# Hash sums of an attention kernel: four rounded products per half, or one float32 product of the raw queries and keys

## The edit

The eight fp32r products of the hash become two float32 products, whose operands are the raw queries (upper 64 partitions of a new tile) and the raw keys (lower 64), loaded by two more transfers for each head. The two products write the two halves of the output partitions, as the value products do. They stand in slot 1, directly behind the value chunk, and wait for the loaded tile and for the eviction of the bank, no longer for rounded parts and remainders. The keys are scaled in place and rounded by ScalarE (two more passes for each head there), and their remainder is taken by GpSimd in slot 3, where the rounding of the keys in slot 0 and VectorE's remainder fall away. Both evictions of a head's output are made in slot 0, the signs are taken in slot 2, and VectorE's statistics come behind its copy. At the start the rounding of the projection goes, and the loads are ordered anew. The named constant BURST is 1, so the value chunks stand where they did.

```diff
     PENALTY = float(2 ** 40)
     PAIR_ROW = pair_row(BITS)
     LAG_NORM, LAG_T, LAG_PV, LAG_OUT = GROUP, TILES, 2 * TILES, 3 * TILES
-    HASH = 3
+    BURST = 1
     BIT_ROWS = 64
...
-    proj_raw = sb("proj_raw", [P, 3, P])
-    proj_high = sb("proj_high", [P, 3, P], F32R)
-    proj_first = sb("proj_first", [P, P], F32R)
-    proj_head = sb("proj_head", [P, 3 * BIT_ROWS], F32R)
-    proj_low = sb("proj_low", [P, 3 * BIT_ROWS], F32R)
-    proj_both = sb("proj_both", [P, 3 * BIT_ROWS], F32R)
-    proj_under = sb("proj_under", [P, 3 * BIT_ROWS], F32R)
+    proj_sides = sb("proj_sides", [P, BIT_ROWS])
+    proj_pairs = sb("proj_pairs", [D, BIT_ROWS])
...
+        def load_both(h, n):
+
+            sp.dma_start(both_raw[n][0:D, :], q_t[h][0:D, :]).then_inc(both_loaded[n], 16)
+            sp.dma_start(both_raw[n][D:P, :], k_t[h][D:P, :]).then_inc(both_loaded[n], 16)
...
             sp.wait_ge(q_low, h - 1)
             sp.wait_ge(k_low, h - 1)
+            sp.wait_ge(bits_summed, h - 1)
+            load_both(h, n)
             load_queries(h, n)
...
         load_queries(0, 0)
-        sp.dma_start(proj_raw[:, :], proj).then_inc(proj_loaded, 16)
         load_keys(0, 0)
+        sp.dma_start(proj_sides[0:D, :], proj[0:D, 0, 0:BIT_ROWS]).then_inc(proj_loaded, 16)
+        sp.dma_start(proj_sides[D:P, :], proj[D:P, 1, 0:BIT_ROWS]).then_inc(proj_loaded, 16)
+        sp.dma_start(proj_pairs[:, :], proj[0:D, 2, 0:BIT_ROWS]).then_inc(proj_loaded, 16)
+        load_both(0, 0)
+        load_both(1, 1)
         load_queries(1, 1)
         load_keys(1, 1)
         load_values(0, 0)
         load_values(1, 1)
+        sp.wait_ge(first_bits_summed, 1)
...
-        def round_keys(pair, h, n, free):
-            pool.wait_ge(k_loaded[n], 16 * pair + 16)
-            if not free:
-                pool.wait_ge(scores_ready, TILES * h - TILES)
-            gate(3)
-            nc.gpsimd.tensor_scalar(k_main[n][:, :], k_raw[n][:, :], SCALE, 1.0,
-                                    ALU.mult, ALU.mult).then_inc(k_high, 1)
-
         def cut_queries(h, n):
 
             pool.wait_ge(q_high, h + 1)
             nc.gpsimd.tensor_tensor(q_main[n][0:D, :], q_raw[n][0:D, :], q_main[n][0:D, :].bitcast(F32),
                                     ALU.subtract).then_inc(q_low, 1)
+
+        def cut_keys(h, n, done):
+
+            if done is not None:
+                pool.wait_ge(normalised, done)
+                gate(3)
+            pool.wait_ge(k_high, h + 1)
+            nc.gpsimd.tensor_tensor(k_mask[n][D:P, :], k_raw[n][D:P, :], k_main[n][D:P, :].bitcast(F32),
+                                    ALU.subtract).then_inc(k_low, 1)
+            pool.wait_ge(k_low, h + 1)
+            gate(3)
...
@@ -393,9 +405,9 @@
                 h = 2 * pair + n
                 more = not (last and n == 1)
                 if i == 0 and more:
-                    round_keys(pair + n, h + 1, 1 - n, begun == 0 and n == 0)
-                if i == 1 and more:
                     cut_queries(h + 1, 1 - n)
+                if i == 3 and more:
+                    cut_keys(h + 1, 1 - n, SLOTS * pair + (s - LAG_NORM) if begun or n else None)
                 if begun or s >= LAG_NORM:
                     normalise(pair, s, not begun and s == LAG_NORM)
...
+        def scale_keys(pair, n):
+            act.wait_ge(k_loaded[n], 16 * pair + 16)
+            nc.scalar.activation(k_raw[n][:, :], k_raw[n][:, :], ACT.Copy, scale=SCALE).then_inc(k_scaled, 1)
+
+        def round_keys(h, n):
+            act.wait_ge(k_scaled, h)
+            high_of(k_main[n][:, :], k_raw[n][:, :]).then_inc(k_high, 1)
...
                 if bringing:
                     bring_first(pair, s, 2 * begun)
                 exponentials(pair, s, bringing)
-                if i == 0 and not (last and n == 1):
-                    round_queries(pair + n, 1 - n)
-                if i < 2 and SLOTS * begun + s >= LAG_OUT:
-                    evict(pair, s, begun)
+                if i == TILES - 2 and not last:
+                    scale_keys(pair + 1, n)
+                if i == TILES - 1 and not last:
+                    round_queries(pair + 1, n)
+                if i == 2 and not (last and n == 1):
+                    round_keys(2 * pair + n + 1, 1 - n)
+                if i == 0 and SLOTS * begun + s >= LAG_OUT:
+                    for j in two:
+                        evict(pair, s, j, begun)
...
+        scale_keys(0, 1)
+        round_queries(0, 1)
...
@@ -603,28 +623,12 @@
         nc.vector.memset(credit[:, 5:6], 0.0).then_inc(dve_zeros, 1)
         dve.wait_ge(dve_zeros, 1)
         nc.vector.memset(bit_scale[D // 2:D, :], 2 * PENALTY)
-        nc.vector.memset(bit_scale[D + D // 2:P, :], 2 * PENALTY)
-
-        dve.wait_ge(proj_loaded, 16)
-        nc.vector.tensor_copy(proj_high[:, :, :], proj_raw[:, :, :]).then_inc(proj_rounded, 1)
-        mid = slice(BIT_ROWS, 2 * BIT_ROWS)
-        nc.vector.tensor_copy(proj_head[:, mid], proj_raw[:, 0, 0:BIT_ROWS])
-        nc.vector.tensor_copy(proj_both[0:D, mid], proj_raw[0:D, 1, 0:BIT_ROWS])
-        nc.vector.tensor_copy(proj_under[D:P, mid], proj_raw[D:P, 1, 0:BIT_ROWS])
-        dve.wait_ge(proj_rounded, 1)
-        for side, part in ((0, proj_low), (1, proj_both)):
-            nc.vector.tensor_tensor(part[D:P, mid], proj_raw[D:P, side, 0:BIT_ROWS],
-                                    proj_high[D:P, side, 0:BIT_ROWS].bitcast(F32), ALU.subtract)
-        nc.vector.tensor_tensor(proj_first[D:P, :], proj_raw[D:P, 2, :], proj_high[D:P, 2, :].bitcast(F32),
-                                ALU.subtract).then_inc(dve_consts, 1)
+        nc.vector.memset(bit_scale[D + D // 2:P, :], 2 * PENALTY).then_inc(dve_consts, 1)
+        dve.wait_ge(dve_consts, 1)
+
         dve.wait_ge(q_high, 1)
         nc.vector.tensor_tensor(q_main[0][0:D, :], q_raw[0][0:D, :], q_main[0][0:D, :].bitcast(F32),
                                 ALU.subtract).then_inc(q_low, 1)
-
-        def cut_keys(h, n):
-            dve.wait_ge(k_high, h + 1)
-            nc.vector.scalar_tensor_tensor(k_mask[n][D:P, :], k_raw[n][D:P, :], SCALE, k_main[n][D:P, :].bitcast(F32),
-                                           ALU.mult, ALU.subtract).then_inc(k_low, 1)
...
@@ -673,17 +677,17 @@
                 h = 2 * pair + n
                 more = not (last and n == 1)
                 maximum(pair, s)
+                if begun or s >= LAG_T:
+                    bring_second(pair, s, 2 * begun)
                 if s % GROUP == 0 and (begun or s):
                     statistics(pair, s)
-                if begun or s >= LAG_T:
-                    bring_second(pair, s, 2 * begun)
-                if i == 1 and more:
-                    cut_keys(h + 1, 1 - n)
-                if i == HASH and more:
+                if i == 2 and more:
                     take_bits(h + 1, 1 - n)
 
-        cut_keys(0, 0)
+        dve.wait_ge(k_high, 1)
         dve.wait_ge(mask_zeros[0], 3)
+        nc.vector.scalar_tensor_tensor(k_mask[0][D:P, :], k_raw[0][D:P, :], SCALE, k_main[0][D:P, :].bitcast(F32),
+                                       ALU.mult, ALU.subtract).then_inc(k_low, 1)
...
-        def sum_bits(h, n, begun):
-
-            pe.wait_ge(q_low, h + 1)
-            pe.wait_ge(k_low, h + 1)
+        def sum_bits(h, n, index, begun):
+
+            pe.wait_ge(both_loaded[n], 32 * index + 32)
             if begun:
                 pe.wait_ge(evicted, 2 * h - 6)
             for j in two:
-                cols = slice(j * HALF, (j + 1) * HALF)
-                at = slice((1 - j) * BIT_ROWS, (3 - j) * BIT_ROWS)
-                mm(side_bank(n), proj_head[:, at], q_main[n][:, cols], start=j == 0, stop=False)
-                mm(side_bank(n), proj_low[:, at], q_main[n][:, cols], start=False, stop=False)
-                mm(side_bank(n), proj_both[:, at], k_main[n][:, cols], start=False, stop=False)
-                last = mm(side_bank(n), proj_under[:, at], k_mask[n][:, cols], start=False, stop=j == 1)
+                last = mm(bank[j * BIT_ROWS:(j + 1) * BIT_ROWS, 6 + n, 0:HALF], proj_sides[:, :],
+                          both_raw[n][:, j * HALF:(j + 1) * HALF], start=True, stop=True)
             last.then_inc(bits_summed, 1)
...
             if not free:
                 pe.wait_ge(exp_done, t - 1)
             if i == 0:
+                pe.wait_ge(q_low, h + 1)
+                pe.wait_ge(k_low, h + 1)
                 pe.wait_ge(bits_parts, 2 * h + 2)
                 pe.wait_ge(bits_moved[n], 16 * pair + 16)
                 pe.wait_ge(high_moved[n], 16 * pair + 16)
@@ -827,24 +829,23 @@
                 n, i = s // TILES, s % TILES
                 h = 2 * pair + n
                 score_unit(pair, h, n, i, SLOTS * pair + s, not begun and s < 2)
-                if i == HASH and not (last and n == 1):
-                    sum_bits(h + 1, 1 - n, begun >= 2 or (begun == 1 and n == 1))
                 if begun or s >= LAG_T:
                     for j in two:
```

(40 more changed lines are left out.)

## The computation

```python
q_bits = (np.einsum('bhsd,dk->bhsk', q, proj) > 0)      # 6 bits for each position
k_bits = (np.einsum('bhsd,dk->bhsk', k, proj) > 0)
mask = q_bucket[:, :, :, None] == k_bucket[:, :, None, :]
scores = np.where(mask, scale * np.matmul(q, k.transpose(0, 1, 3, 2)), -1000000000.0)
attn = softmax(scores)                                  # over the keys
x = attn @ v                                            # then heads side by side: (1536, 512)
h = np.maximum(np.maximum(x @ w1, x @ w2), x @ w3) @ w_out
y = g(h @ w_in) @ w_out2                                # g: a clamped square, elementwise
```

## Baseline

| what | us |
|---|---|
| median of 3 runs | 754.29 (754.07 to 754.63) |
| the profiled execution | 753.02 |
| its span | 751.2 |
| PE busy | 729.0 |
| DVE busy | 440.9 |
| POOL busy | 393.4 |
| ACT busy | 308.1 |

### One profiled run, no edit

How to read it: one execution, slowest core, us unless ns; L and a number is a source line. 1 busy time by engine, 2 the same in 40 slices (tenths; PEclk the granted TensorE clock), 3 DMA queues, 4 the chain that set the end, 5 groups by cost and what they waited for, 6 DMA issues and landing times.

```text
span 751.2 us, 12397 instructions
## 1 busy us (share of the span) xinstructions
PE 729.0 (97%) x3988; PEld 625.5 (83%) x3988; DVE 440.9 (59%) x690; ACT 308.1 (41%) x604; POOL 393.4 (52%) x457
## 2 busy tenths in 40 slices
PE   6799999999999999999999999989999999999997
PEld 5666677667766689999989899969999999999996
DVE  6888888888887535442255555562544225555554
ACT  3566666676666621111243434331111123434343
POOL 5666867768676645243564545460433355545441
PEclk8999999999999999999999999999999999999999
DMA  4223222232223021111122211313111122211212
GB/s 164 58 58 109 86 66 67 70 113 74 65 67 104 26 85 42 63 42 46 47 84 70 70 56 56 126 42 126 56 49 42 49 70 68 72 56 56 65 33 84
DMA packets 22458, 52.17 MB, mean 69 GB/s; under 512 B 2740, under 2 KB 4916, under 8 KB 22440
## 3 DMA queue, kind: packets, MB, share of 16 engines
q1 hardware_dynamic: 20712, 48.80, 21.2%
q10 hardware_dynamic: 1728, 3.15, 1.1%
HBM read 45.29 MB, written 3.15 MB: 64 GB/s over the span
## 4 chain that ended last, share of the span: by engine, by line
PE 77%; DVE 11%; ACT 6%; issue 4%; DMA 1%; DVEq 0%; SPq 0%; ACTq 0%
PE bank L862 15%; PE bank L864 15%; PE bank L863 15%; PE bank L803 10%; PE bank L790 8%; PE bank L818 7%; DVE work_c L746 6%; PE bank L821 4%; DVE work_a L743 3%; ACT work_a L563 2%; ACT g_high L461 2%; ACT work_b L561 1%; PE bank L775 1%; PE bank L778 1%; PE bank L776 1%
## 5 line engine op out<-in xcount | busy, mean ns | idle before, releaser
L334 POOL TENSOR_TENSOR gate_cell<-identity 1x1 f32<-1x1 f32 x137 | 26.3, 192 | 328.7 <-PE bank L864 251.2
L746 DVE TENSOR_TENSOR work_c<-work_a,work_b 128x384 f32<-128x384 f32 x64 | 82.2, 1285 | 73.8 <-ACT work_a L563 73.8
L667 DVE TENSOR_REDUCE minus_max<-bank 128x1 f32<-128x768 f32 x96 | 91.7, 956 | 35.0 <-PE bank L821 32.7
L374 POOL TENSOR_SCALAR weights<-weights,row_inv,row_uniform 128x768 f32<-128x768 f32 x96 | 104.6, 1094 | 0.0
L484 ACT ACTIVATE weights<-bank,minus_max 128x768 f32<-128x768 f32 x96 | 86.4, 900 | 41.1 <-DVE minus_max L667 41.1
L424 POOL TENSOR_TENSOR ring_low<-ring_raw,ring_high 128x512 fp32r<-128x512 f32 (+2 forms) x52 | 99.6, 1915 | 4.3
L862 PE MATMUL bank<-x_high,ring_high 128*128 x288 | 96.7, 336 | 0.0
L863 PE MATMUL bank<-x_low,ring_high 128*128 x288 | 96.6, 335 | 0.0
L864 PE MATMUL bank<-x_high,ring_low 128*128 x288 | 96.5, 335 | 0.0
L862 PE MATMUL bank<-y_high,ring_high 128*128 128x384 f32 x256 | 86.9, 339 | 1.6 <-ACT work_b L561 1.6
L864 PE MATMUL bank<-y_high,ring_low 128*128 128x384 f32 x256 | 86.8, 339 | 0.0
(11 more groups left out here) (109 smaller groups left out, 1395.1 us busy)
## 6 DMA issues: line engine op xcount, KB each, us to landing
ring_raw<-w_up SPq DMA_DIRECT2D x12, 768.0 KB, 4.4
ring_raw<-w_in SPq DMA_DIRECT2D x32, 256.0 KB, 2.7
out_raw<-w_out SPq DMA_DIRECT2D x32, 256.0 KB, 2.6
q_raw<-q_t SPq DMA_DIRECT2D x16, 384.0 KB, 3.4
k_raw<-k_t SPq DMA_DIRECT2D x16, 384.0 KB, 4.1
v_raw<-v_r SPq DMA_DIRECT2D x16, 192.0 KB, 2.4
ring_raw<-w_mid SPq DMA_DIRECT2D x8, 384.0 KB, 3.0
out<-staged ACTq DMA_DIRECT2D x12, 256.0 KB, 2.5
```

The costliest lines, as they stand in the source:

```text
L374: nc.gpsimd.tensor_scalar(w, w, row_inv[:, col:col + 1], row_uniform[:, col:col + 1], ALU.mult, ALU.add).then_inc(normalised, 1)
L667: nc.vector.tensor_reduce(minus_max[:, s:s + 1], bank[:, 2 * (i % 2):2 * (i % 2) + 2, 0:HALF], AX.XY, ALU.max, negate=True).then_inc(max_r ...
L746: nc.vector.tensor_tensor(work_c[:, j, :], work_a[:, j, :], work_b[:, j, :], ALU.add).then_inc(g_ready, 1)
```

## Timing with the edit

The kernel now needs 1.6% less time.

The changed kernel took 741.82 us in the median (740.99 to 743.00), against 754.18 us for the kernel before beside it: a ratio of 0.984, 95% interval 0.982 to 0.986. The profiled execution, 743.00 us with a span of 741.2, was the longest of the four. Timed again with another set of executions, the same kernel took 739.11 us (739.07 to 739.27) against 753.35, a ratio of 0.981 (0.979 to 0.982).

What follows compares the result with a forecast made beforehand. It took TensorE's instructions to bound the steady heads, but not the first two. Savings of 9.5 us in thirteen steady heads and 5.5 us at start and first heads sum to 15.0: 754.3 - 15.0 = 739.3 us, range 734.5 to 745.5.

Steps and rivals of the forecast that it cites:

- a hash at 0.68 us: Steady heads: four float32 records behind a value chunk replace 1.42 us, saving 0.74 us a head, 9.5 us over thirteen.
- three threats: Counter-effects on the attention: more ScalarE work, a GpSimd pass and early evictions, with about half a microsecond of slack seen.
- ScalarE's extra passes: Attention heads: ScalarE was expected to get about 0.8 us more work per head.
- GpSimd's two-input pass among its normalisations: Attention heads: GpSimd still has a two-input pass of 1.82 us, now between its normalisations.
- the evictions half a microsecond ahead of the hash: Slot 1: the hash comes soon after both evictions, with about half a microsecond of slack seen.
- The strongest case against it: GpSimd's 1.82 us pass whole in TensorE's path in 15 heads: 27 us lost, 766 us; slower was given 0.03.
- the 5.5 us for the start and the first heads together: Start and first two heads, not bound by TensorE: an earlier hash, freed mask-row waits and less VectorE work save 5.5 us.
- The first hash: Start: it no longer needs the projection's rounding, only loads and the identity, so comes an estimated 1.5 us earlier.
- The mask rows: First heads: mask rows moved before the head ends, freeing most of 3.1 us of score waits (2.57 and 0.56).
- VectorE's relief: First heads: VectorE, which sets the pace there, loses a remainder per head; no separate size given.
- the feed-forward part, forecast to stay: Feed-forward part after the attention: expected to stay as it was, contributing nothing to the 15.0 us.

## Looking back

### Why the prediction was right, and where its terms were off

**The main cause.** TensorE never pauses in the steady heads, and the hash became shorter there. The steady stretch fell from 228.36 to 218.31 us, by 10.05, and that is 13 hashes at 1.42 - 0.65 = 0.77 us. It was 218.31 in both profiles of the changed kernel, whose spans are 10.0 and 13.9 us shorter than before: in the first the other terms cancel, in the second they add 3.9 us (start and first heads 3.2, feed-forward part 0.7). Each hash is now four float32 records where it was eight fp32r records. The prediction priced a hash at 0.68 us, from 28 value records that run back to back at the attention's end, and had 9.5 us: mechanism and count held, and the size was 0.5 us short.

**The form and the place both earn it.** With the form alone changed, the products still between scores and transposes, a head took 15.09 us, against 15.55 before and 14.78 with the whole change. Hence 0.46 us a head comes from four float32 records in place of eight fp32r ones, and 0.31 from standing behind a value chunk. The same two products cost 0.96 us between instructions of another form and 0.65 behind their own. With the products moved between scores and transposes in the changed kernel the hash again cost 0.95. There the products themselves took 0.80 us, the scores ahead of them 0.44 instead of 0.35, and the transposes behind them 0.80 instead of 0.745. The value chunk shares with the hash both the 64 output columns and the float32 type, and the scores and transposes have 128 columns; which of the two properties makes the neighbour cheap, no run separates. The Trainium skill, "TensorEngine Tiling (Array Packing)", Key Properties, says that a change of tiling mode drains TensorE while tiles of one mode run in parallel; 0.96 against 0.65 us agrees with it, though no run here shows the drain by itself. The prediction was right to take its price from a run of equal records, for this place.

**TensorE stayed without a pause.** The prediction named three threats: ScalarE's extra passes, GpSimd's two-input pass among its normalisations, and the evictions half a microsecond ahead of the hash. None made TensorE wait in the steady heads, where PE is busy 218.31 of 218.31 us. ScalarE's extra work was larger than the 0.8 us a head of the prediction: its two new passes take 0.83 us each, and its busy time in the steady heads rose by 164.18 - 147.85 = 16.3 us, 1.26 a head. The strongest case against it, 27 us for GpSimd's pass in TensorE's path, did not happen at all. The slack was not large, though. With the signs taken one slot later, together with the statistics, VectorE's copies came late and TensorE lost 0.40 us a head, 5.2 us in all.

**The term that was mis-sized** is the 5.5 us for the start and the first heads together. The first profile shows 0.6 us (first value chunk at 40.53 against 41.11), the second 3.2 (37.92). Its parts:

- The first hash: the prediction had it 1.5 us earlier, and it came 1.42 earlier (7.63 against 9.05). The first score gained 1.95 (11.23 against 13.18).
- The mask rows: their transfer was indeed moved off the path, and waits of 2.57 and 0.56 us vanished. But the first two heads together became shorter only by 27.93 - 26.69 = 1.24 us in the second profile, and longer by 1.37 in the first. What stood behind the removed wait was the next bound. In the second profile the scores of these heads wait 4.2 us in all for exponentials, where it was 1.0 before the change, and the exponentials wait 6.0 us for maxima. In head 0 two of VectorE's maxima, at 17.59 and 20.39 us, begin only as its signs and its statistics end.
- VectorE's relief: the prediction counted on one remainder less per head there. The first head shows no such relief: a remainder of 0.95 us went, and the first statistics instruction grew from 0.17 to 1.35 us. In the steady heads of the changed kernel the first statistics instruction, on three columns, takes 0.95 us in the mean against 0.17 before, because it ends when GpSimd's two-input passes end. These are rows of VectorE and then of GpSimd in the changed kernel (start, length):

```profile
166.19 0.96 DVE L671 TENSOR_REDUCE minus_max<-bank 128x1 f32<-128x768 f32 x1
167.07 0.55 DVE L648 COPY pt<-bank 128x384 f32<-128x384 f32 x1
167.65 0.64 DVE L657 TENSOR_SCALAR row_alone<-minus_max 128x3 f32<-128x3 f32 x1
...
174.33 2.10 DVE L657 TENSOR_SCALAR row_alone<-minus_max 128x3 f32<-128x3 f32 x1
```

```profile
166.44 1.82 POOL L372 TENSOR_TENSOR k_mask<-k_raw,k_main 64x768 fp32r<-64x768 f32 x1 [1.81 <-ACT k_main L473]
...
172.81 1.81 POOL L399 TENSOR_TENSOR x_low<-x_sum,x_high 128x768 f32 x1
174.59 1.81 POOL L363 TENSOR_TENSOR q_main<-q_raw,q_main 64x768 fp32r<-64x768 f32 x1
```

GpSimd's pass over the keys ends at 168.26 and the statistics instruction at 168.29; the statistics instruction after it ends at 176.43, where the second of two other passes ends at 176.40. The maximum and the copy, which read the PSUM bank, ran on under the keys' pass. Over the steady heads, kernel before against changed kernel, the totals nearly cancel. These are groups of VectorE from 45 to 250 us (busy, mean ns, idle before), first in the kernel before, then in the changed one:

```profile
L626 DVE SCALAR_TENSOR_TENSOR k_mask<-k_raw,k_main 64x768 fp32r<-64x768 f32 x13 | 25.1, 1933 | 0.4
L653 DVE TENSOR_SCALAR row_alone<-minus_max 128x3 f32<-128x3 f32 x26 | 4.4, 169 | 0.8
```

```profile
L657 DVE TENSOR_SCALAR row_alone<-minus_max 128x3 f32<-128x3 f32 x28 | 26.7, 952 | 0.4
```

25.1 us of remainder left VectorE, and 22.3 us of being held came back. But little of it comes from the pass that was moved. Of the 28 instructions 13 met the keys' remainder, at 0.63 us each, about 6 us of hold in all. Twelve met the queries' remainder, alone or behind that of a head's output, as in the rows at 174 us, and took 17.8 us together. GpSimd made both of these passes before the change too; the statistics, which then stood ahead of VectorE's copy and not behind it, missed them. Whether their new place or the new hours of GpSimd's passes made them meet, no run separates. With the keys' remainder back on VectorE the held instruction still took 24.5 us, and VectorE was busy for 177.2 us of these 205, against 167.7 with the whole change and 167.8 before. So the move by itself relieved VectorE, and the holds by the other passes took that back.

The remainder itself had been held before: 1.93 us in the mean, where the one at the start, with GpSimd idle or filling, took 0.95. The Trainium skill, "SBUF — State Buffer", SBUF: two separate sides, describes a port pair that VectorE and GpSimd share under an exclusive lock, which the later one waits for until the other's instruction ends; the 168.26 and 168.29 above agree.

That the hold costs time in the first heads is suggested by one run, not shown. With GpSimd's pass for the keys cut from 768 columns to 8 the held instruction of head 0 fell from 1.34 to 0.17 us and the first value chunk came 1.05 us earlier, less than the 2.61 us by which two profiles of one kernel differ. That it costs nothing later is clear from the steady stretch of that run, 218.32 us. With the remainder back on VectorE the kernel took 742.47 us and its steady stretch 219.6, 1.3 us more, so the engine that does this pass is worth little there.

The total was met more closely than its terms. Of the 15.0 us forecast, 12.4 came in the first set of executions and 14.2 in the second. In the profile of the second, the steady heads gave 0.5 us more than forecast, the start and first heads 2.3 less, and the feed-forward part, forecast to stay, gave 0.7; that 739.11 us lies so near the forecast 739.3 is in part luck.

**Between the two sets of executions.** In the first profile head 1's keys were scaled only at 13.37, as their load had just landed, and ScalarE, whose first exponential stands behind these passes, began it at 14.85. In the second it scaled them at 11.77 and began at 13.26. That is 1.59 of the 2.61 us by which the first value chunks differ. The other 1.0 goes along with the granted clock, 0.66 in head 0 of the first profile and 0.86 in the second; that the clock is its cause is not shown. With the keys' load put first, they were scaled at 9.23, and the first exponential, at 13.43, waited 1.24 us for its maximum and no longer for ScalarE's own passes. That order is not shown to be faster in the median: 740.81 us, from executions between 739.10 and 745.89. What made the longest of those, and the clock, differ stays open.

### What to carry to other kernels

Where TensorE never pauses, price a change by its instructions there, and read the price from a stretch in which the same form has the same neighbours: the same two products cost 0.65 us behind their own kind and 0.96 between others. Before counting on a freer VectorE, look where its small SBUF instructions fall beside GpSimd's two-input passes, old ones included: here 25.1 us of work left it and 22.3 us of being held came back, most of it beside passes that were there before. A wait that is removed in a stretch bound by latency gives back only the distance to the next bound: of 3.1 us of waits, 1.24 us came out here.

### What the runs showed of the hardware that was not expected

A 128x3 instruction of VectorE, 0.17 us alone, took 0.95 us in the mean beside GpSimd's 1.82 us passes over two SBUF tensors, and 2.10 us beside two of them in a row, while maxima over 768 columns of PSUM kept their 0.96 us. And the landing of one transfer issued at 6.7 us moved between executions of the same program from before 11.8 to 13.3 us, and ScalarE, whose first exponential stood behind its pass over that tile, began it at 14.85 instead of 13.26.
